# Two blocks of engine programs made one, with explicit waits between the parts

**Profile.** The page is one execution under the profiler, slowest core; times in us unless marked ns, Lnnn a source line. Parts: engine busy times, 40 slices in busy tenths (PEclk is TensorE's granted clock), DMA queues, the critical chain, the costliest instruction groups (busy, mean ns, idle before and its releaser), DMA issues. The chain is left out here.

```text
span 963.2 us, 21810 instructions
## 1 busy us (share of the span) xinstructions
PE 911.3 (95%) x9288; PEld 872.7 (91%) x9288; DVE 577.1 (60%) x1139; ACT 421.1 (44%) x854; POOL 152.0 (16%) x159
## 2 busy tenths in 40 slices
PE   0779799999999999999999999999999999999998
PEld 0768788999999999999999999999999999999997
DVE  6787698878888888878778864462232222222221
ACT  3332465564654644744654644672222222222221
POOL 1614203403305205125024000000000000000000
PEclk9989799999999999999999999999999999999999
DMA  9740540240240420510600100601101011010000
GB/s 269 220 129 34 166 99 2 52 99 2 64 86 3 91 59 3 116 34 2 149 3 13 40 1 2 246 1 75 49 1 50 1 50 50 1 50 26 1 25 25
DMA packets 112513, 57.51 MB, mean 60 GB/s; under 512 B 92448, under 2 KB 108064, under 8 KB 111904
## 3 DMA queue, kind: packets, MB, share of 16 engines
q1 hardware_dynamic: 112416, 56.11, 21.6%
HBM read 45.09 MB, written 11.01 MB: 58 GB/s over the span
## 5 line engine op out<-in xcount | busy, mean ns | idle before, releaser
L1301 DVE TENSOR_TENSOR product<-bank,a_copy 128x384 f32<-128x384 f32 x64 | 35.7, 558 | 227.7 <-PE bank L1327 227.7
L1118 PE MATMUL bank<-x_hi,w_in_hi 128*128 128x384 f32 x384 | 137.5, 358 | 0.6 <-DVE x_lo L944 0.6
L1118 PE MATMUL bank<-g_hi,w_out_hi 128*128 128x384 f32 x384 | 132.9, 346 | 0.8 <-DVE g_lo L955 0.8
L1325 PE MATMUL bank<-y_hi,w_hi 128*128 128x384 f32 x384 | 130.5, 340 | 2.3 <-SPq L1243 2.3
L1327 PE MATMUL bank<-y_hi,w_lo 128*128 128x384 f32 x384 | 130.4, 340 | 0.0
L1326 PE MATMUL bank<-y_lo,w_hi 128*128 128x384 f32 x384 | 130.2, 339 | 0.0
L1120 PE MATMUL bank<-x_hi,w_in_lo 128*128 128x384 f32 x384 | 129.3, 337 | 0.0
L1119 PE MATMUL bank<-x_lo,w_in_hi 128*128 128x384 f32 x384 | 129.2, 336 | 0.0
L1120 PE MATMUL bank<-g_hi,w_out_lo 128*128 128x384 f32 x384 | 129.0, 336 | 0.0
L1119 PE MATMUL bank<-g_lo,w_out_hi 128*128 128x384 f32 x384 | 128.6, 335 | 0.0
L661 ACT ACTIVATE g_hi<-gated 128x384 fp32r<-128x384 f32 x128 | 67.2, 525 | 134.2 <-DVE gated L950 134.1
(11 more groups left out here) (127 smaller groups left out, 1829.3 us busy)
## 6 DMA issues: line engine op xcount, KB each, us to landing
v_leaf<-in_v_dram SPq DMA_DIRECT2D x8, 576.0 KB, 5.3
v_rows<-in_v_dram SPq DMA_DIRECT2D x64, 72.0 KB, 2.8
middle<-middle_out SPq DMA_DIRECT2D x8, 576.0 KB, 2.8
out_dram<-out_rows SPq DMA_DIRECT2D x8, 576.0 KB, 3.3
w_rows<-in_moe_w_dram SPq DMA_DIRECT2D x8, 512.0 KB, 10.0
f_leaf<-in_f_logit_dram SPq DMA_DIRECT2D x28, 144.0 KB, 3.2
k_leaf<-in_k_dram SPq DMA_DIRECT2D x28, 144.0 KB, 3.3
q_leaf<-in_q_dram SPq DMA_DIRECT2D x28, 144.0 KB, 3.4
```

What stands on the lines that cost most here:

```text
L1118: nc.tensor.matmul(o, w[0], b[0], start=first, stop=False)
L1325: nc.tensor.matmul(o, w[0], b[0], start=first, stop=False)
```

**Starting point.**

- median of 3 runs: 964.29 us
- the profiled execution: 964.89 us, span 963.2 us
- PE (TensorE matmul) busy: 911.3 us, 95% of the span, 9288 matmuls
- DVE (VectorE), ACT (ScalarE), POOL (GpSimd) busy: 577.1, 421.1, 152.0 us
- mean granted clock of TensorE: 0.985 of full speed
- matmuls of the second part (L1325, L1326, L1327): 130.5, 130.2, 130.4 us, 384 each of three kinds
- idle of PE before L1325: 2.3 us in all, released by SyncE's queue at L1243

**Reference program.**

```python
def _attn_ref(q, k, v, f_logit):            # B, H, S, D = 4, 8, 768, 48
    f = 1.0 / (1.0 + np.exp(-f_logit))
    state = np.zeros((B, H, D, D), dtype=np.float32)
    for t in range(S):
        state = f[:, :, t, :, None] * state + np.einsum('bhd,bhe->bhde', k[:, :, t], v[:, :, t])
        y[:, :, t] = np.einsum('bhd,bhde->bhe', q[:, :, t], state)

def _moe_ref(x, w_in, w_out):               # 3072 tokens, 384 -> 2048 -> 384
    h = x @ w_in
    g = np.where(h >= 1, h, np.where(h <= -1, 0.0, (h + 1) ** 2 / 4))
    return g @ w_out

def _moe2_ref(x, w1, w2, w3, w_out):        # 384 -> 1024 -> 1024 -> 384
    a, b = x @ w1, x @ w2
    return ((a * b) @ w3) @ w_out
```

**Modification.**

`second_part` no longer opens a block. It returns one function per engine, and each engine's program of the first part calls its own at the end. SyncE's load of the second unit's input stands ahead of the first part's last store, behind a wait on the last hidden piece of the first part. Loads wait for the stored unit that they read, instead of for all 8; TensorE waits once for the low parts of all later weights (`later_lo`), for the first unit's low parts on `y_first_lo`, and with its first down-projection for the last evacuation of the first part (`y_saved`). Semaphore counts set ahead by `sem_inc` go, and the counts waited for with them. Arithmetic, shapes, buffers and the order of work on each compute engine stay. GpSimd has no program in the second part in either kernel. The diff, with lines that were only moved to another depth left out:

```diff
         first_part(nc, locals())
-        second_part(nc, locals())
...
+        given.update(later_pieces=later_pieces, later_lo=later_lo, y_first_lo=y_first_lo, y_saved=y_saved)
+        rest = second_part(nc, given, ctx)
...
             sp.dma_start(second["y_first"][:], middle[0]).then_inc(y_first_in, 16)
+            wait(sp, "h_mm", last, T1)
+            rest["load_second"](sp)
             sp.wait_ge(y_saved, UNITS + 1)
             sp.dma_start(middle[UNITS - 1], ys[:]).then_inc(middle_out, 16)
+            rest["sync"](sp)
...
             save(UNITS - 1)
+            rest["scalar"](act)
...
                                         second["y"][0][:, 0, d].bitcast(F32), ALU.subtract).then_inc(y_first_lo, 1)
+            rest["vector"](dve)
...
             turn_of_units(UNITS)
+            rest["tensor"](pe)
...
-        block = ctx.enter_context(nc.Block())
-
-        @block.sync
-        def _(sp):
-            def load(unit, r):
-                sp.dma_start(yf[r][:], middle[unit]).then_inc(y_in[r], 16)
...
-            sp.sem_inc(saved, 1)
-            sp.sem_inc(y_in[0], 16)
-            sp.sem_inc(sems["y_hi"], KD)
-            sp.sem_inc(sems["y_lo"], KD)
-            sp.wait_ge(middle_out, 16 * UNITS)
-            load(1, 1)
...
+    def wait_low(eng, unit, n):
+
+        if unit:
+            wait(eng, "y_lo", unit - 1, n)
+        else:
+            eng.wait_ge(y_first_lo, n)
+
+    def load(sp, unit, r):
+        sp.wait_ge(middle_out, 16 * (unit + 1))
+        sp.dma_start(yf[r][:], middle[unit]).then_inc(y_in[r], 16)
+
+    def load_second(sp):
+        load(sp, 1, 1)
+
+    def sync(sp):
+        def store(unit, r):
+            sp.wait_ge(saved, unit + 1)
...
+        for u in range(UNITS):
+            if u + 2 < UNITS:
+                wait_low(sp, u, KD)
+                load(sp, u + 2, u % 2)
+            store(u, u % 2)
...
+        def down(f, u):
+            wait(pe, "p_lo", u, f + 1)
+            if f == 0 and u:
+                pe.wait_ge(saved, u)
+            elif f == 0:
+                pe.wait_ge(y_saved, UNITS + 1)
...
+        pe.wait_ge(later_lo, len(later_pieces))
+        for u in range(UNITS):
+            unit(u, u % 2)
+
+    return dict(load_second=load_second, sync=sync, scalar=scalar, vector=vector, tensor=tensor)
```

More of the change, by code:

```diff
@@ L1196, in _, with second_part @@
             turn_of_units(UNITS)
-def second_part(nc, given):
+            rest["tensor"](pe)
+def second_part(nc, given, ctx):
     middle, middle_out, out, banks, place, first = (given[n] for n in "middle middle_out out banks place first".split())
     DM, F2, UNIT, UNITS, KD, T2, TT = (given[n] for n in "DM F2 UNIT UNITS KD T2 TT".split())
+    later_pieces, later_lo, y_first_lo, y_saved = (given[n] for n in "later_pieces later_lo y_first_lo y_saved".split())
     acc, a_bank, b_bank = banks[0:3], banks[3:5], banks[5:7]
@@ L1204, in second_part @@
     HALF = T2 // 2
[L1206 to L1226, removed]
-        block = ctx.enter_context(nc.Block())
-        @block.sync
-        def _(sp):
-            def load(unit, r):
-                sp.dma_start(yf[r][:], middle[unit]).then_inc(y_in[r], 16)
[L1235 to L1238, removed]
-            sp.sem_inc(saved, 1)
-            sp.sem_inc(y_in[0], 16)
-            sp.sem_inc(sems["y_hi"], KD)
-            sp.sem_inc(sems["y_lo"], KD)
-            sp.wait_ge(middle_out, 16 * UNITS)
-            load(1, 1)
[L1246 to L1343, removed]
-                for t in range(TT):
-                    last = in_parts(acc[t][:, 0:DM], [w[:, f % RING, t * P:(t + 1) * P] for w in pp],
-                                    [w[:, f] for w in wp], f == 0, f == T2 - 1)
-                last.then_inc(sems["down_mm"], 1)
[L1349 to L1354, removed]
-                    if f + 2 < T2:
-                        up(f + 2, u, r)
-                down(T2 - 1, u)
-            for u in range(UNITS):
-                unit(u, u % 2)
@@ new lines, in second_part @@
+    wab, wp = (first["w1"][0:2], first["w2"][0:2]), first["w_joined"][0:2]
+    y = first["y"]
+    yf = [first["y_first"], place("y_whole", [P, KD, UNIT], over="y_hi", skip=4 * 2 * KD * UNIT)]
+    pf = place("product", [P, RING, UNIT], over="y_lo", skip=4 * 2 * KD * UNIT)
+    pp = [place(f"product_{n}", [P, RING, UNIT], F32R, over=o) for n, o in (("hi", "w_out_hi"), ("lo", "w_out_lo"))]
+    af = place("a_copy", [P, 2, UNIT], over="product_hi", skip=4 * RING * UNIT)
+    os_ = place("out_rows", [P, 2, TT, DM], over="product_lo", skip=4 * RING * UNIT)
@@ new lines, in second_part, with sem, wait @@
+    per_unit = dict(y_hi=KD, y_lo=KD, a_mm=T2, b_mm=T2, a_copied=T2, product=T2, p_hi=T2, p_lo=T2, down_mm=T2)
+    sems = {n: ctx.enter_context(nc.semaphore(f"b_{n}")) for n in per_unit}
+    def sem(name):
+        return ctx.enter_context(nc.semaphore(f"b_{name}"))
+    y_in = [sem(f"y_in{i}") for i in range(2)]
+    saved = sem("saved")
+    stored = [sem(f"stored{i}") for i in range(2)]
+    def wait(eng, name, unit, n):
+        eng.wait_ge(sems[name], unit * per_unit[name] + n)
+    def wait_low(eng, unit, n):
[3 more added lines that the diff above has]
+            eng.wait_ge(y_first_lo, n)
@@ new lines, in load @@
+    def load(sp, unit, r):
[6 more added lines that the diff above has]
+            sp.wait_ge(saved, unit + 1)
+            sp.dma_start(out[unit * UNIT:(unit + 1) * UNIT, :].rearrange("(t p) n -> p t n", p=P), os_[:, r])\
+                .then_inc(stored[r], 16)
+        for u in range(UNITS):
[3 more added lines that the diff above has]
+            store(u, u % 2)
+        for r in range(2):
+            sp.wait_ge(stored[r], 16 * (UNITS // 2))
@@ new lines, in scalar, with split, a_copy, high @@
+    def scalar(act):
+        def split(unit, r, landed):
+            act.wait_ge(y_in[r], landed)
+            for d in range(KD):
+                nc.scalar.activation(y[0][:, r, d], yf[r][:, d], ACT.Copy).then_inc(sems["y_hi"], 1)
+        def a_copy(f, u):
+            wait(act, "a_mm", u, f + 1)
+            nc.scalar.activation(af[:, f % 2], a_bank[f % 2][:, 0:UNIT], ACT.Copy).then_inc(sems["a_copied"], 1)
+        def high(f, u):
+            wait(act, "product", u, f + 1)
+            nc.scalar.activation(pp[0][:, f % RING], pf[:, f % RING], ACT.Copy).then_inc(sems["p_hi"], 1)
+        def save(u, r):
+            wait(act, "down_mm", u, T2)
+            if u >= 2:
+                act.wait_ge(stored[r], 16 * (u // 2))
+            for t in range(TT):
+                last = nc.scalar.activation(os_[:, r, t], acc[t][:, 0:DM], ACT.Copy)
+            last.then_inc(saved, 1)
+        def unit(u, r):
+            for f in range(T2):
+                a_copy(f, u)
+                if f:
+                    high(f - 1, u)
+                if f == HALF and u + 1 < UNITS:
+                    split(u + 1, 1 - r, 16 * ((u + 2) // 2))
+            high(T2 - 1, u)
+            save(u, r)
+        for u in range(UNITS):
+            unit(u, u % 2)
@@ new lines, in vector, with split, product, low @@
+    def vector(dve):
+        def split(unit, r):
+            for d in range(KD):
+                wait(dve, "y_hi", unit - 1, d + 1)
+                nc.vector.tensor_tensor(y[1][:, r, d], yf[r][:, d], y[0][:, r, d].bitcast(F32), ALU.subtract)\
+                    .then_inc(sems["y_lo"], 1)
+        def product(f, u):
+            wait(dve, "a_copied", u, f + 1)
+            wait(dve, "b_mm", u, f + 1)
+            nc.vector.tensor_tensor(pf[:, f % RING], b_bank[f % 2][:, 0:UNIT], af[:, f % 2], ALU.mult)\
+                .then_inc(sems["product"], 1)
+        def low(f, u):
+            wait(dve, "p_hi", u, f + 1)
+            nc.vector.tensor_tensor(pp[1][:, f % RING], pf[:, f % RING], pp[0][:, f % RING].bitcast(F32), ALU.subtract)\
+                .then_inc(sems["p_lo"], 1)
+        def unit(u, r, more):
+            for f in range(T2):
+                product(f, u)
+                if f:
+                    low(f - 1, u)
+                if f == HALF and more:
+                    split(u + 1, 1 - r)
+            low(T2 - 1, u)
+        for u in range(UNITS):
+            unit(u, u % 2, u + 1 < UNITS)
@@ new lines, in tensor, with in_parts, up, unit @@
+    def tensor(pe):
+        def in_parts(o, w, b, first, last_):
+            nc.tensor.matmul(o, w[0], b[0], start=first, stop=False)
+            nc.tensor.matmul(o, w[0], b[1], start=False, stop=False)
+            return nc.tensor.matmul(o, w[1], b[0], start=False, stop=last_)
+        def up(f, u, r):
+            if f >= 2:
+                wait(pe, "product", u, f - 1)
+            for m, bank, name in ((0, a_bank, "a_mm"), (1, b_bank, "b_mm")):
+                for kk in range(KD):
+                    if f == 0 and m == 0:
+                        wait_low(pe, u, kk + 1)
+                    last = in_parts(bank[f % 2][:, 0:UNIT], [w[:, kk, f * P:(f + 1) * P] for w in wab[m]],
```

(20 more changed lines are left out.)

**Predicted.** The prediction took TensorE to bound the kernel before and after the change. 2.46 us for the turn plus 1.6 us for the clock made 4.1 us off 964.3, giving 960.2 us, range 959.2 to 961.9.

**Outcome.** Change in run time: -0.31%.

The changed kernel took 961.04 us (median of 7, 960.79 to 962.95) against 964.14 us (median of 7, 963.41 to 965.39): ratio 0.9969, 95% interval 0.9960 to 0.9979, 3.1 us less. The profiled execution took 962.95 us, its span is 961.2 us; it is the slowest of the seven.

The account below looks back on a forecast made before the run.

Parts of the forecast that it names:

- The hole, 2.46 us off: Turn from first to second part: next matmul starts 0.18 us later instead of 2.64, so 2.46 us come off the end.
- What the hole was made of: At the turn, TensorE waited for the last evacuation, SyncE's issue of the last store (0.32 us) and the barrier itself.
- The data are there, the moved load and the new waits are free: At the second part's start, inputs and banks are ready; moved loads of y cost nothing and explicit waits are met.
- The clock, 1.6 us off: Behind the turn's idle stretch, granted clock falls to 0.50, then 0.88; the lost 1.6 us were expected back.
- the sum: Whole kernel: 2.46 us at the turn plus 1.6 us of clock, 4.1 us off 964.3.
- The rival with a new stall elsewhere: Where TensorE runs on, a new wait or instruction-fetch stall opens an equally long hole, clock dips twice: about 967 us.

Follow-up runs that it names:

- seven middle holes: Changed kernel with TensorE waiting at each of the second part's 7 unit turns for the evacuations and two more ScalarE copies; 981.12 us, ratio 1.0175.

**Why the prediction was right, and where its sum was too large.**

The kernel became faster because TensorE no longer stands idle at the turn between its two parts: that is 2.46 us in the traces. In both traces of the kernel before, a stretch of half clock behind the idle time cost some 1.6 us more; how much of this the gain of the medians holds is not settled. The gain was 3.1 us (964.14 to 961.04 us, ratio 0.9969, interval 0.9960 to 0.9979). The prediction said 960.2 us, a gain of 4.1, with a range of 959.2 to 961.9 that holds the time. Point by point:

- **The hole, 2.46 us off: right.** The first matmul of the second part starts 0.18 us behind the last of the first part in both traces of the changed kernel, 2.64 us in both of the kernel before. When the two blocks were put back with all the explicit waits kept, the starts were 2.58 us apart, and the time was 963.95 us, level with the kernel before (ratio 0.9997).
- **What the hole was made of: right.** I named the last evacuation, the issue of the last store, and the barrier. From the start of the first part's last matmul, the evacuation ended 1.63 us later, the issue another 0.35, and the second part began 0.66 us after that. With the evacuation and the store behind the barrier, the starts were 1.26 us apart; VectorE's last work ended 0.79 us in, and the barrier and its crossing took the other 0.47. A wait for the evacuation without any barrier cost 1.55 us.
- **The data are there, the moved load and the new waits are free: right.** No wait of TensorE shows at the turn. The first part's last evacuation is asked for by the second part's first down-projection alone, 54 matmuls in, and is done by then: in the first trace it ends at 653.70 us, and that matmul starts at 661.74. With these waits kept and the two blocks put back the time was that of the kernel before, so the gain isn't theirs.
- **The clock, 1.6 us off: the mechanism is right, the size is shown only in the traces.** The prediction took the 0.50 and 0.88 of granted clock behind the hole in one trace for a price paid every time. It is paid by idle time: with TensorE held back 4.9 us idle the clock fell to 0.50, with the same delay filled with unused matmuls it stayed at 1.00, and the stretch from the turn to the last matmul was 1.56 us shorter. But behind a hole of this length it is not certain. Both traces of the kernel before have it behind 2.30 us idle, the kernel with the two blocks put back had 2.24 us idle and no dip in its trace. In a kernel with seven holes of 2.60 us, 2 of 7 were followed by a dip. With 1.68 us it was 0 of 7, with 3.64 us 7 of 7.
- **What that makes of the sum: open in part.** All 85 executions of the kernel before that were timed have a mean of 964.45 us, the 12 of the changed kernel 961.25: 3.20 us. The hole, with the 0.07 us by which the matmuls behind a hole without a dip come late, is 2.53 of that. This leaves 0.67 us, with a standard error of 0.2, where the traces have a dip of 1.56. It can be read in two ways. If the kernels are otherwise equal, a dip stood behind the turn in some 45% of the executions (30 to 60% by one standard error). If it stood there every time, as in both traces, the changed kernel's head, its first 120 us, was 0.9 us longer on average. The single times speak against the first way as a free draw: one of 1.56 us in 45% of the executions would widen a standard deviation of 0.69 us (the changed kernel's 12) to 1.04, and the 85 have 0.80. No run counted the dips behind the old turn, so this stays open. The forecast of 4.1 us holds for the turn (4.10 and 4.08 us in the two pairs of traces), and the whole kernel gained about 1 us less.
- **The rival with a new stall elsewhere: did not come.** The traced span of the changed kernel was only 2.0 us shorter, though the stretch from the turn to the last matmul was 4.10 shorter, since a ScalarE instruction at the end of the head stood at 121.40 us against 119.27. Traced again, the two kernels stood at 120.44 and 120.03, and the variants with the same first part at 118.10 to 120.44. The head moves by the execution, in stretches where the granted clock is between 0.57 and 1.00, so the 2.13 us are no lasting loss; one of up to 0.9 us is neither shown nor excluded. Behind the turn no wait of TensorE stands in either trace of the changed kernel, and the pages of both kernels list the same instruction transfers (74 packets of 1.21 MB and 23 of 0.19 MB). What sets the head and the single dip was not tried.

What decides, behind holes of equal length, whether a dip follows and how long it lasts was not shown: equal holes of 2.6 us in one execution were followed by 9, 8 or no matmuls at 0.32 us.

**What to carry to other kernels.**

Read a barrier as its own price, counted from the end of the last engine's work (here 0.5 to 0.7 us), plus what it waits for (here 2.0 us from the start of TensorE's last matmul, 0.8 when the evacuation and the store stood behind it), and ask for which of that the next stage has a use; if its data and banks are there, let the programs run on and put each wait at the first instruction that needs it. A clock dip seen behind an idle stretch in one or two traces need not be paid every time: put the same hole several times into one kernel and count, and behind holes of 1.7 us, where none of eight had a dip, count the hole alone. Where single executions differ by 1 to 2 us from a restless head, compare a stretch behind it in the traces, here from the turn to the last matmul, which repeats to 0.02 us while the dip does; but then do not take its gain for that of the whole kernel.

**What the runs showed of the hardware.**

- Whether TensorE's granted clock falls from 1.00 to 0.50 behind an idle stretch does not follow from its length alone: in one execution each, 0 of 7 holes had the fall with starts 1.68 us apart, 2 of 7 with 2.60 us, 7 of 7 with 3.64 us.
- The dip need not start with the first matmul. In the kernel before, the matmuls ran at 0.18 us for 1.3 us first and then at 0.32 us; in the kernel with seven middle holes they were slow from the restart on.
- The length of the hole alone does not set how long the dip lasts: a single hole with starts 4.89 us apart was followed by 10 matmuls at 0.32 us, the first of seven with 3.64 us by 10 too, and each of the six others of that kernel by 17 or 18.
- Without a dip, a restart still costs some 0.1 us: the second matmul behind a hole comes 0.25 to 0.29 us behind the first, not 0.18.
- A barrier between two blocks lets TensorE start 0.47 to 0.66 us after the end of the last work that it waits for (three kernels).
